# Attention coefficients on the Vector engine: three instructions on two tensors each, or five on one

### What is the reference?

```python
    a = np.exp(scores)
    a /= a.sum(-1, keepdims=True) + 1e-09
    local = np.matmul(a, v)
    ...
    mem_ret = np.einsum('bhsd,bhde->bhse', q_p, M_prev)
    mem_norm = np.einsum('bhsd,bhd->bhs', q_p, z_prev)[..., None] + 1e-06
    mem_out = mem_ret / mem_norm
    g = 1.0 / (1.0 + np.exp(-beta))[None, :, None, None]
    return (g * mem_out + (1 - g) * local).astype(np.float32)
```

### Which lines change?

The sum of `o_sb` and the two small constants becomes two instructions, one for each constant as an immediate, over 128x5 elements each. The reciprocal stays. The product of `rden` and the gates becomes two instructions, each with one [128, 1] column of the gates as its scalar. The counts of the semaphores follow.

```diff
             def finish_head(h):
                 n, a = h // 2, h % 2
-                pool.wait_ge(coef_ready, h + 1)
+                pool.wait_ge(coef_ready, 2 * (h + 1))
...
             def coefficients(h):
                 a = h % 2
                 dve.wait_ge(o_ready, NT * (h + 1))
-                dve.tensor_tensor(den[:, :, :], o_sb[a][:, :, D::DV],
-                                  bass.AP(eps, 0, [[2, P], [0, NT], [1, 2]]), ALU.add).then_inc(fin_chain, 1)
-                dve.wait_ge(fin_chain, 2 * h + 1)
+                for m, tiny in enumerate((1e-9, 1e-6)):
+                    dve.tensor_scalar(den[:, :, m], o_sb[a][:, :, D + DV * m], tiny, None, ALU.add
+                                      ).then_inc(fin_chain, 1)
+                dve.wait_ge(fin_chain, 3 * h + 2)
                 dve.reciprocal(rden[:, :, :], den[:, :, :]).then_inc(fin_chain, 1)
-                dve.wait_ge(fin_chain, 2 * h + 2)
+                dve.wait_ge(fin_chain, 3 * h + 3)
                 if h >= 2:
                     dve.wait_ge(parts_done, 2 * (h - 1))
-                dve.tensor_tensor(coef[a][:, :, :], rden[:, :, :], gates[:, h:h + 1, :].to_broadcast([P, NT, 2]),
-                                  ALU.mult).then_inc(coef_ready, 1)
+                for m in range(2):
+                    dve.tensor_scalar(coef[a][:, :, m], rden[:, :, m], gates[:, h, m:m + 1], None, ALU.mult
+                                      ).then_inc(coef_ready, 1)
```

### Where does the old version spend its time?

The page is one execution under the profiler, slowest core; times in us unless marked ns, Lnnn a source line. Parts: engine busy times, 40 slices in busy tenths (PEclk is TensorE's granted clock), DMA queues, the critical chain, the costliest instruction groups (busy, mean ns, idle before and its releaser), DMA issues. The chain is left out here.

```text
span 1394.5 us, 21917 instructions
## 1 busy us (share of the span) xinstructions
PE 1160.1 (83%) x6132; PEld 946.9 (68%) x6132; DVE 855.1 (61%) x1614; ACT 548.9 (39%) x1096; POOL 577.0 (41%) x595
## 2 busy tenths in 40 slices
PE   2988888898799999999999999287777766777775
PEld 2877777777588888888888887165555555565554
DVE  2678777776423333333333332478888889888885
ACT  2556655563312111121111111255455545555453
POOL 5688887883100000010001000265565556655563
PEclk9999999998899999999999999599999999999998
DMA  6878898772300000000000003220302604401300
GB/s 132 200 202 206 219 234 222 198 196 69 118 16 16 16 16 31 15 15 15 31 15 15 15 16 121 96 82 31 136 31 77 206 23 151 149 23 49 118 20 1
DMA packets 66939, 123.43 MB, mean 89 GB/s; under 512 B 9946, under 2 KB 21506, under 8 KB 66886
## 3 DMA queue, kind: packets, MB, share of 16 engines
q1 hardware_dynamic: 62278, 111.27, 28.2%
q0 software_dynamic: 4608, 11.51, 2.8%
HBM read 70.60 MB, written 16.23 MB: 62 GB/s over the span
## 5 line engine op out<-in xcount | busy, mean ns | idle before, releaser
L1455 DVE TENSOR_TENSOR wL<-w_sb,wH 128x512 fp32r<-128x512 f32 x250 | 278.3, 1144 | 29.0 <-ACT wH L1336 25.6
L1225 POOL TENSOR_TENSOR wL<-w_sb,wH 128x512 fp32r<-128x512 f32 x150 | 210.1, 1426 | 36.5 <-ACT wH L1336 36.0
L740 POOL DMA_INDIRECT idlist<-ids,pos x18 | 18.9, 1048 | 448.7 <-DVE pos L980 448.7
L925 DVE TENSOR_TENSOR gs<-pg,sig 128x512 f32<-128x512 f32 x54 | 37.3, 691 | 243.7 <-ACT sig L863 243.7
L1336 ACT ACTIVATE wH<-w_sb 128x512 fp32r x300 | 166.4, 619 | 36.3 <-issue 20.8
L1275 PE MATMUL ph<-wH,cxH 128*128 128x512 f32 x200 | 85.7, 429 | 74.5 <-DVE wL L1455 69.9
L1275 PE MATMUL pyc<-wH,hH 128*128 128x512 f32 x200 | 92.1, 460 | 55.9 <-DVE hL L1471 55.9
L863 ACT ACTIVATE sig<-pg 128x512 f32<-128x512 f32 x54 | 32.3, 598 | 248.1 <-PE pv L777 248.1
L367 PE MATMUL heads_out<-v_hl,pTH 128*128 128x208 f32 x480 | 129.3, 300 | 0.0
L369 PE MATMUL heads_out<-v_hl,pTL 128*128 128x208 f32 x480 | 123.0, 288 | 0.0
L1275 PEld LDWEIGHTS ph<-wH,cxH 128*128 128x128 f32 x200 | 38.0, 190 | 102.2 <-DVE wL L1455 89.9
(11 more groups left out here) (187 smaller groups left out, 3049.3 us busy)
## 6 DMA issues: line engine op xcount, KB each, us to landing
w_sb<-w SPq DMA_DIRECT2D x64, 512.0 KB, 4.1
kH_st<-kH SPq DMA_DIRECT2D x64, 144.0 KB, 2.7
kL_st<-kL SPq DMA_DIRECT2D x64, 144.0 KB, 3.1
gv_raw<-gv_chunks SPq DMA_DIRECT2D x12, 512.0 KB, 5.6
v_raw<-v_pairs SPq DMA_DIRECT2D x16, 320.0 KB, 4.1
y_mid<-yr SPq DMA_DIRECT2D x18, 264.0 KB, 2.1
q_raw<-q_pairs SPq DMA_DIRECT2D x16, 288.0 KB, 3.7
k_raw<-k_pairs SPq DMA_DIRECT2D x16, 288.0 KB, 5.1
```

The source lines that it names most:

```text
L1225: pool.tensor_tensor(wL[:, half, i, :], raw(slot, half, i), wH[:, half, i, :].bitcast(F32), ALU.subtract).then_inc(w_low_pool, 1)
L1455: dve.tensor_tensor(wL[:, half, i, :], raw(slot, half, i), wH[:, half, i, :].bitcast(F32), ALU.subtract).then_inc(w_low_dve, 1)
```

### What were the times without the change?

| what | value |
|---|---|
| median of 3 runs | 1393.14 us (1392.11 to 1397.37) |
| profiled execution, its time | 1396.2 us |
| its span | 1394.5 us |
| PE / DVE / ACT / POOL busy, whole span | 83% / 61% / 39% / 41% |
| attention, 100 to 200 us: PE / DVE / ACT / POOL busy | 87.69 / 77.47 / 60.73 / 85.11 us |
| attention, 200 to 300 us: PE / DVE / ACT / POOL busy | 89.82 / 76.39 / 59.92 / 82.47 us |
| `den` of the first and of the last head starts | 44.6 us, 348.5 us |
| `den` of four successive heads starts | 106.17, 114.99, 125.28, 134.13 us |
| DVE's `rden` (L512), 32 times, min / median / max | 216 / 216 / 219 ns |
| POOL waits for `coef`, 45 to 349 us | 66.6 us, 21 times |

### Did it help?

Change in run time: +0.79%.

| | before | after |
|---|---|---|
| median | 1392.28 us (1389.47 to 1397.37, 8 runs) | 1404.57 us (1400.93 to 1405.27, 8 runs) |
| ratio | | 1.0079, 95% interval 1.0063 to 1.0096 |
| profiled execution, its time | 1396.2 us | 1404.99 us |
| its span | 1394.5 us | 1403.1 us |
| first `den` to last `den` of attention | 44.6 to 348.5 us: 303.9 us | 44.1 to 354.3 us: 310.2 us |

The kernel is slower by 12.3 us in the medians, by 8.6 us between the two profiled spans. Of the 8.6 us, 6.3 lie in attention. The 2.8 us behind it lie in stages that the change doesn't touch. Over the eight profiles of this study that rest is between 1043 and 1053 us.

A forecast was written before the change was run, and what follows sets the result against it. Attention was taken as paced by a loop through PE, DVE and ACT; about half of 5 to 8 us of added instructions counts, 3 us, with 8 us more possible from a delayed second `den`: 1396 us, 1387 to 1403 in 8 of 10 cases.

The forecast's parts named there:

- one operand alone doesn't escape the stall: DVE's coefficients in attention: single-tensor instructions still wait for POOL, as copy L1451 does (up to 1523 ns); stall kept, not doubled.
- The rival by which they would never wait: Strided five-element instructions behave like the reciprocal; 15 us of excess go, less added instructions: about 1382 us; faster by over 0.5%: 0.14.
- a second sum might fall behind POOL's split: A second `den` overtaken by POOL's `v_hl` puts reciprocal and products behind the stall: 0.5 us in up to 16 heads, 8 us.
- The size of what is added: Two more DVE instructions per head, 0.08 to 0.12 us each: 0.16 to 0.24 us a head, 5 to 8 us over 32.
- smooth heads hide part in DVE's idle time, stretched heads little, so about half counts: 3 us: In attention, about half of the 5 to 8 us of added instructions reaches the time: 3 us.

### Why was the prediction wrong: a cost taken too low, and a clock left out?

The prediction was 1396 us, 1387 to 1403; measured were 1404.57 us, 12.3 us above the 1392.28 us of before. It named slower as the way but allowed only 3 us for it, a quarter of what was measured.

**The main cause.** The change puts two more small instructions per head on the path from the coefficients to the next row maximum, and takes nothing away. This lengthens smooth heads, those in which no instruction of the coefficients waits for POOL, by 0.25 us each (8.82 to 9.07 us). And TensorE's granted clock falls to its lower level, 1.2 GHz, behind eleven stretched heads instead of six, at about 1.3 us each (a stretched head is one in which the instructions of the coefficients wait for POOL, for 0.8 to 1.4 us in all). With TensorE kept busy in the gap behind the stall by ten idle transposes, so that its clock stayed at 1.00, the same change cost 7.2 us (1384.0 to 1391.18 us) and not 10.8 to 12.3. So some 3 to 5 us of the loss went through the clock (3.6 or 5.1 us by the medians, 3.0 us by the means), uncertain by about 2.5 us. With only the sum split in two, which adds 0.07 us to a smooth head, the kernel was 7.3 us slower than the kernel before, and the clock fell behind 13 of 13 stretched heads: instruction time alone, some 2 us over 32 heads, doesn't explain that. The 7.2 us are an upper bound for instruction time in attention, since the two profiles of that pair differ by 3.5 us there and the rest lies mostly in later stages that the change doesn't touch.

**The step that one operand alone doesn't escape the stall: right.** The prediction said that the single-tensor instructions would still wait for POOL, from a single-tensor copy elsewhere that took up to 1523 ns. After the change the pair of products takes 1.29 us in stretched heads and ends 0.16 us behind POOL's `v_hl`, and 0.36 us in smooth ones. The rival by which they would never wait, with 1382 us, fell. The reciprocal was never stretched (216 to 218 ns in 32 executions), also while POOL's `v_hl` ran beside it, though it reads one tensor as the new instructions do: the number of tensors doesn't decide it. Whether the operation does or the shape (128x10 against 128x5 with a stride), no run separates. The Trainium skill, SBUF — State Buffer, section "Who interferes with whom", says that copy, cast and `tensor_scalar` can, where their operands allow it, enter a mode which takes both of DVE's port pairs, one of them shared with GpSimd, and that `tensor_tensor` with two inputs in SBUF contends with a GpSimd instruction that reads SBUF as well. By that rule the change swaps one claimant for another, and the trace agrees: 1.24 us for the stretched product before, 1.29 us for the pair after.

**The step that a second sum might fall behind POOL's split: didn't happen.** In the kernel with the change the longest `den` is 437 ns. The 8 us set aside for it were not needed.

**The size of what is added: slightly low.** The prediction took 0.16 to 0.24 us per head; it is 0.26 us (0.53 to 0.79 us from `den` to the row maximum). Of that the second sum adds 0.07 us and the two products 0.18 us.

**The step that failed: "smooth heads hide part in DVE's idle time, stretched heads little, so about half counts: 3 us".** It was the other way round. Smooth heads hid nothing. DVE's two idle times in a smooth head were 0.62 and 0.81 us before and are 0.69 and 0.81 us after: they are there still, and the head is 0.25 us longer. They come later in the head than the coefficients. Right behind the coefficients TensorE's transposes wait for DVE's `pTL`; they start 0.14 us behind its end, before and after, so that the added 0.26 us delay them in full. Stretched heads hid most of it, since POOL's `v_hl` ends their stall anyway: without a fall of the clock and without a wait for keys the step was 10.15 us before and is 10.21 and 10.24 us after. With the clock held the added instructions cost 7.2 us in the medians of the whole kernel, against the 3 us of the prediction, and 3.5 us in attention itself by one pair of profiles; that the last is near 3 us is luck. A like error was made about the stall: with it removed altogether by moving a POOL instruction, 10 to 20 us were expected and 3.5 us gained, since TensorE then waited 20.4 us in all for the next pair's keys and its clock fell behind some of these waits.

**The other step that failed, by being left out: TensorE's clock.** The prediction put it at nothing; it cost some 3 to 5 us. The profile before already showed it. The prediction compared the step behind one stretched head, 10.29 us, with a smooth one and called the difference the stall. Six other steps of the same kind were 11.33 to 11.50 us, and in those the granted clock was 0.52 to 0.60 over 3.5 us, with 14 to 17 matmuls done instead of 28. The Trainium skill, TensorE: Matmul & The Clock Gate, Part 1, says that a monitor passes fewer clock pulses when TensorE was less busy recently. These falls begin near the end of a gap of 1.25 us or more and vanish when the gap is filled, which agrees with it.

**What stays open.** What decides whether the clock falls behind a given gap. With the sum alone split, the gap was 1.25 us, as before (1.26), and the clock fell in 13 of 13; in the kernel before it fell behind six of nine gaps of 1.25 to 1.27 us, and after the change it stayed at 1.00 behind a gap of 1.39 us. Where the stall strikes moved as well: before, POOL held up the sum and not the product in three heads, TensorE's gap was at most 1.05 us there and the clock never fell; after the change the product was stretched in all thirteen. So the link from the added instructions to more falls is shown by counting in one profile of each kernel, not by a mechanism.

### What carries over to other kernels?

In a loop of three engines that wait for each other, look at what follows the place where an instruction is added: if an engine waits right there, price the instruction in full. Idle time of the same engine later in the loop is no slack for it. Cutting a small instruction of ten elements into two of five saves nothing on each (161 ns both ways) and does not keep it from waiting for POOL; look at POOL's timeline to see which instruction it ends with. Where a stall leaves TensorE idle for about 1.3 us, look at the granted clock of the stretch behind it before putting a price on the stall.

### What the chip showed that was not expected

Ten transposes whose result nobody reads, 1.26 us of TensorE per pair of heads in a gap, made the kernel 9.8 us faster without the change and 13.4 us with it. A gap of 1.25 us that cost its own length cost another 1.3 us through the clock where the clock fell behind it. And the product with a scalar per partition takes 67 ns longer on five elements than the sum with an immediate does (228 against 161 ns in the median); how much of it is the scalar and how much the operation, no run separates.
